# Prologue of a fused attention and two-layer-pair kernel: pooled scores ahead of their turn's transposes, mixing and gathering in two parts, the first g in PSUM, high parts of the weights in another order

## The edit

Seven edits, all in the prologue and in the first steps of the dense part.

1. PE: in the turns in which the pooled units 4 and 5 get their scores, the scores now stand ahead of the transposes of that turn, and most `keep_warm` products go. `scores(6)` stands behind `transposes(4)`, ahead of `transposes(5)`, and no longer between the halves of `hidden(0)` and `hidden(1)`.
2. PE: `mixes` of the pooled units is cut in "main" and "last" (the 16 last queries, only unit 4). Both mains stand first; a new semaphore `mixed_main` counts them. `mixes(4, "last")` waits for `first_heads`.
3. DVE: `gather` of units 4 and 5 is cut in "first" (the piece of the first tile) and "rest". Order now: both firsts, the four `xl` of tile 0, both rests. `top_score(6)` and `maximum(6)` stand ahead of the firsts, and `guard(6)`, `invert(6)`, `normalise(6)` stand behind the rests, ahead of the first g.
4. `place_of_g`: g(0) is in PSUM bank 3 and g(1) over h(1), in place of the tiles `fn`.
5. ACT: `hi_of_out(0, 1)`, `(0, 2)` come ahead of the four `xh`, `exponentials(6)` right behind them, and `hi_of_out(0, 3)` and `hi_of_in(1, ...)` follow one for each step.
6. DVE: the two `lo_of_out` stand in steps 0 and 1 in place of steps 1 and 2.
7. POOL: the last sum for the pooled values (`vd`) stands ahead of the split of w_in.

```diff
@@ -278,7 +278,7 @@
         def place_of_g(s):
-            return fn[s % 2][:, :] if s < 2 else ps[:, h_bank(s), 0:NT] if s < STEPS else rem[s % 2][:, :]
+            return ps[:, 3, 0:NT] if s == 0 else ps[:, h_bank(s), 0:NT] if s < STEPS else rem[s % 2][:, :]
         def o_count(s, j):
             return KC * s + j + 1 if s < STEPS else KC * STEPS + 3 * (s - STEPS) + j + 1
...
@@ -510,7 +510,7 @@
                         mm = nc.tensor.transpose(both_banks(u)[:, n * P:(n + 1) * P], p_u[:, n * P:(n + 1) * P], eye_f)
                 mm.then_inc(transposed, 1)
-            def mixes(u):
+            def mixes(u, part="all"):
                 kind, b, n, hs = UNITS[u]
                 p_t, bank = pt_of(u), banks(u)
                 pe.wait_ge(evacuated, after(u + 1))
@@ -531,15 +531,15 @@
                     else:
                         pe.wait_ge(v_accumulated, 16 + 48 * b)
-                    for h4 in range(4):
+                    for h4 in range(4 if part != "last" else 0):
                         h, p, i = 4 * hs + h4, h4 % 2, head_slot(u, h4)
                         mm = MM(ps[p * D:(p + 1) * D, bank + h4 // 2, 0:QF], vd[:, h * D:(h + 1) * D],
                                 p_t[:, i * P:(i + 1) * P], start=True, stop=False)
-                    for h4 in range(4):
+                    for h4 in range(4 if part != "last" else 0):
                         p, keys, o = h4 % 2, slice(32 * h4, 32 * h4 + QL), last_keys(u)
                         mm = MM(ps[p * D:(p + 1) * D, bank + h4 // 2, 0:QF], vd[keys, DM + hs * D:DM + (hs + 1) * D],
                                 p_t[keys, o:o + P], start=False, stop=True)
-                    if hs == 0:
+                    if hs == 0 and part != "main":
                         def last(h):
                             pair, p = h // 2, h % 2
                             rows = 2 * QL * pair + QL * p
@@ -554,7 +554,7 @@
                                 keys, o = slice(32 * (h % 4), 32 * (h % 4) + QL), last_keys(u) + P
                                 mm = MM(dst, vd[keys, DM + g * D:DM + (g + 1) * D], p_t[keys, o + rows.start:o + rows.stop],
                                         start=False, stop=True)
-                mm.then_inc(mixed, 1)
+                mm.then_inc(*((mixed, 1) if part == "all" else (mixed_main, 1) if part == "main" else (mixed, 2)))
             def hidden(s, parts=range(KC)):
                 m, t, c = s // STEPS, s // FC, s % FC
@@ -562,7 +562,7 @@
                 if s < 2:
                     pe.wait_ge(gathered, after(4))
-                elif s < 4:
+                elif s == 2:
                     pe.wait_ge(g_done, after(s - 2 + 1))
                 elif s < STEPS:
                     pe.wait_ge(gl_done, after(s - 2 + 1))
...
@@ -638,7 +638,7 @@
                         mm.then_inc(o_done, 1)
-            FILL = {0: 7, 1: 2, 2: 6, 3: 1, 4: 1, 5: 0}
+            FILL = {0: 7, 1: 2, 2: 6, 3: 1, 4: 0, 5: 0}
             def next_scores(u):
                 pe.wait_ge(gathered, after(bank_user(u) + 1))
@@ -652,28 +652,29 @@
                     next_scores(k + 1)
                 if 0 <= k - 2:
                     mixes(k - 2)
-                if k == 4:
-
-                    pe.wait_ge(gathered, after(2))
-                    keep_warm(3, 2)
+                if 4 <= k + 1 < FIRST:
+
+                    next_scores(k + 1)
                 if k == 5:
                     pe.wait_ge(gathered, after(3))
-                    keep_warm(4, 6)
+                    keep_warm(3, 6)
                 if 0 <= k - 1:
                     transposes(k - 1)
-                if 4 <= k + 1 < FIRST:
-
-                    next_scores(k + 1)
-            keep_warm(4, 6)
-            mixes(FIRST - 2)
+            scores(FIRST)
             transposes(FIRST - 1)
-            keep_warm(4, 6)
-            mixes(FIRST - 1)
+
+            mixes(FIRST - 2, "main")
+            mixes(FIRST - 1, "main")
+
+            pe.wait_ge(first_heads, after(1))
+            mixes(FIRST - 2, "last")
+
+            pe.wait_ge(gathered, after(4))
+            keep_warm(2, 4)
             hidden(0, range(0, 2))
             hidden(1, range(0, 2))
-            scores(FIRST)
             def attention(place):
                 done, now = unit_at(place, TO_MIX), unit_at(place, 0)
@@ -740,10 +741,7 @@
             def tanh_of_h(s):
                 sc.wait_ge(h_done, after(s + 1))
-                if s in (2, 3):
-                    sc.wait_ge(gl_done, after(s - 1))
-                else:
-                    sc.wait_ge(g_done, after(s - 1))
+                sc.wait_ge(g_done, after(s - 1))
                 nc.scalar.activation(fn[s % 2][:, :], ps[:, h_bank(s), 0:NT], ACT.Tanh).then_inc(f_done, 1)
             def sine_of_r(s):
@@ -787,13 +785,12 @@
                     exponentials(k)
                 if k == FIRST:
                     hi_of_out(0, 0)
-            split_x(0, 0)
-            split_x(0, 1)
+            hi_of_out(0, 1)
+            hi_of_out(0, 2)
+            for kc in range(KC):
+                split_x(0, kc)
+            exponentials(FIRST)
             hi_of_in(1, 0)
-            hi_of_in(1, 1)
-            split_x(0, 2)
-            split_x(0, 3)
-            hi_of_out(0, 1)
             def attention(place):
                 now, turned = unit_at(place, 0), unit_at(place, TO_TRANSPOSE)
@@ -809,13 +806,10 @@
                 tanh_of_h(s + AHEAD)
                 attention(2 * s + 1)
                 g_hi(s + AHEAD)
-                if s == -AHEAD:
-                    exponentials(FIRST)
-                if s in (-1, 0):
+                if s == -2:
+                    hi_of_out(0, 3)
+                if s <= 0:
                     hi_of_in(1, s + 3)
-                if s == 1:
-                    hi_of_out(0, 2)
-                    hi_of_out(0, 3)
...
@@ -912,18 +906,23 @@
                     op = TT(p, scores_of(u)[:, :, :, 0:P], r.broadcast_to([P, nb, k // nb, P]), ALU.mult)
                 op.then_inc(normed, 1)
-            def gather(u):
+            def gather(u, part="all"):
                 b, n = UNITS[u][1:3]
                 bank = banks(u)
-                ve.wait_ge(mixed, after(u + 1))
-
-                ve.wait_ge(gathered, after(u))
+                if part == "first":
+
+                    ve.wait_ge(mixed_main, after(u - 3))
+                    ve.wait_ge(gathered, after(4))
+                else:
+                    ve.wait_ge(mixed, after(u + 1))
+
+                    ve.wait_ge(gathered, after(u))
                 t = (max(e for _, _, _, _, e, _ in PIECES[u]) - 1) // NT
                 if t >= 2:
                     ve.wait_ge(xl_done, after(KC * (t - 1)))
-                for part, p0, p1, a, e, adds in PIECES[u]:
-                    if part == "local":
+                for of, p0, p1, a, e, adds in {"all": PIECES[u], "first": PIECES[u][:1], "rest": PIECES[u][1:]}[part]:
+                    if of == "local":
                         src = ps[:, bank:bank + 2, 0:PAIRS * QW].rearrange("p h (a q) -> p h a q", a=PAIRS)
                         first = b * S + n * QB
                         if e - a == QB:
...
@@ -959,9 +958,7 @@
                                 op = nc.vector.tensor_tensor(dst, dst, src, ALU.add)
                             else:
                                 op = nc.vector.tensor_copy(dst, src)
-                        if u < FIRST and a == 0:
-                            op.then_inc(first_heads, 1)
-                op.then_inc(gathered, 1)
+                op.then_inc(first_heads if part == "first" else gathered, 1)
             def split_x(t, kc):
                 ve.wait_ge(xh_done, after(KC * t + kc + 1))
@@ -1036,23 +1033,30 @@
                 nc.vector.tensor_tensor(two, *pairs_of, ALU.add).then_inc(pair_summed_v, 1)
                 ve.wait_ge(pair_summed_v, after(hf + 1))
                 nc.vector.tensor_tensor(out_of, two[:, :, :, 0], two[:, :, :, 1], ALU.add).then_inc(qk_summed_v, 1)
-            for k in range(-1, FIRST + 2):
-                if 0 <= k - 1 < FIRST:
+            for k in range(-1, FIRST):
+                if 0 <= k - 1:
                     guard(k - 1)
                     invert(k - 1)
                     normalise(k - 1)
                 if 0 <= k - 2:
                     gather(k - 2)
-                if k == FIRST:
-                    split_x(0, 0)
-                    split_x(0, 1)
                 if k + 1 < FIRST:
                     top_score(k + 1)
                     maximum(k + 1)
-            split_x(0, 2)
-            split_x(0, 3)
+            guard(FIRST - 1)
+            invert(FIRST - 1)
+            normalise(FIRST - 1)
             top_score(FIRST)
             maximum(FIRST)
+            gather(FIRST - 2, "first")
+            gather(FIRST - 1, "first")
+            for kc in range(KC):
+                split_x(0, kc)
+            gather(FIRST - 2, "rest")
+            gather(FIRST - 1, "rest")
+            guard(FIRST)
+            invert(FIRST)
```

(22 more changed lines are left out.)

8 lines of the change are left out of this document (4 added, 4 removed).

## What the kernel has to compute

```python
# q, k, v: (4, 8, 576, 64) f32; factor = 4; Sd = 144
q_d, k_d, v_d = mean over groups of 4 positions of q, k, v
out_d = softmax(scale * q_d @ k_d.T) @ v_d               # pooled attention, 144 x 144 for each head
out_up = np.repeat(out_d, factor, axis=2)                # each pooled row back on its 4 positions
mask = np.abs(pos[:, None] - pos[None, :]) < factor      # local attention, 7 keys for each query
out_local = softmax(where(mask, scale * q @ k.T, -1e9)) @ v
x = (out_up + out_local) as (2304 tokens, 512)
h = x @ w_in;   g = h - tanh(h);   x = g @ w_out          # (512, 2048), (2048, 512)
h = x @ w2_in;  g = h * cos(h);    out = g @ w2_out
```

## The kernel as it stood

| | before |
|---|---|
| median of 3 runs | 902.79 us |
| the runs | 899.61 to 903.53 us |
| the profiled execution | 899.96 us, its span 898.2 us |
| busy over the span | PE 885.2 us (99%), PEld 821.9 us, DVE 524.8 us, ACT 359.7 us, POOL 144.4 us |

### Profiler output for the unedited kernel

One profiled execution on the slowest core, in us unless ns is written; L12 is line 12 of the kernel. 1 busy time (PEld: TensorE's weight loads), 2 busy tenths in 40 slices (PEclk: granted clock), 3 DMA queues, 4 the chain that ended last, 5 costly groups with the idle time before them and its releaser, 6 DMA issues.

```text
span 898.2 us, 15484 instructions
## 1 busy us (share of the span) xinstructions
PE 885.2 (99%) x6120; PEld 821.9 (92%) x6120; DVE 524.8 (58%) x1070; ACT 359.7 (40%) x987; POOL 144.4 (16%) x169
## 2 busy tenths in 40 slices
PE   8889999999999999999999999999999999999998
PEld 6789999999999999999999999999998999999997
DVE  5744555455544532332243987777777777777775
ACT  5544343433543432232232443443443543533433
POOL 5777301000200000000289700000000000000000
PEclk9999999999999999999999999999999999999999
DMA  9962049003910200100244301001001000000000
GB/s 321 323 150 104 25 130 205 31 25 132 197 37 25 84 1 1 71 5 32 85 140 140 117 1 36 36 1 36 36 1 35 36 1 1 36 1 1 36 1 35
DMA packets 25464, 60.86 MB, mean 68 GB/s; under 512 B 2224, under 2 KB 5424, under 8 KB 25392
## 3 DMA queue, kind: packets, MB, share of 16 engines
q1 hardware_dynamic: 22656, 50.70, 16.3%
q0 software_dynamic: 2736, 9.18, 5.8%
HBM read 50.43 MB, written 9.44 MB: 67 GB/s over the span
## 4 chain that ended last, share of the span: by engine, by line
PE 97%; DVE 2%; ACT 1%; DMA 0%; issue 0%; SPq 0%
PE ps L588 45%; PE ps L617 22%; PE ps L636 22%; PE ps L525 1%; PE ps L506 1%; PE ps L484 1%; PE ps L478 1%; PE ps L510 1%; PE ps L495 1%; PE ps L536 1%; DMA qk<-qkx_in 0%; PE ps L458 0%; DVE gl L988 0%; DVE ps L862 0%; PE ps L540 0%; PE ps L551 0%
## 5 line engine op out<-in xcount | busy, mean ns | idle before, releaser
L588 PE MATMUL ps<-xh,wi_hi 128*128 128x384 f32 x768 | 261.3, 340 | 0.1
L588 PE MATMUL ps<-xh,wi_lo 128*128 128x384 f32 x768 | 258.0, 336 | 0.0
L588 PE MATMUL ps<-xl,wi_hi 128*128 128x384 f32 x768 | 257.3, 335 | 0.0
L588 PEld LDWEIGHTS ps<-xh,wi_hi 128*128 128x128 f32 x768 | 144.2, 188 | 6.7 <-issue 0.8
L588 PEld LDWEIGHTS ps<-xl,wi_hi 128*128 128x128 f32 x768 | 144.3, 188 | 4.0
L588 PEld LDWEIGHTS ps<-xh,wi_lo 128*128 128x128 f32 x768 | 144.1, 188 | 0.0
L758 ACT ACTIVATE gh<-rem 128x384 fp32r<-128x384 f32 x96 | 50.5, 526 | 213.4 <-PE ps L636 141.9
L981 DVE TENSOR_TENSOR ps<-ps,fn 128x384 f32<-128x384 f32 x94 | 53.0, 564 | 139.1 <-ACT fn L747 139.1
L617 PE MATMUL ps<-gh,wo_hi 128*128 128x384 f32 x384 | 131.7, 343 | 2.5 <-DVE wo_lo L974 2.5
L617 PE MATMUL ps<-gl,wo_hi 128*128 128x384 f32 x384 | 128.5, 335 | 0.0
L617 PE MATMUL ps<-gh,wo_lo 128*128 128x384 f32 x384 | 128.4, 334 | 0.0
(11 more groups left out here) (121 smaller groups left out, 1069.5 us busy)
## 6 DMA issues: line engine op xcount, KB each, us to landing
qk<-qkx_in SPq DMA_DIRECT2D x20, 512.0 KB, 5.0
wi_raw<-w_in_in SPq DMA_DIRECT2D x32, 256.0 KB, 4.2
wo_raw<-w_out_in SPq DMA_DIRECT2D x8, 1024.0 KB, 7.3
qkd<-qkf_in POOLq DMA_DIRECT2D x9, 640.0 KB, 6.4
vb<-vx_in SPq DMA_DIRECT2D x20, 256.0 KB, 3.6
y_between<-stage SPq DMA_DIRECT2D x6, 768.0 KB, 4.5
x<-y_between SPq DMA_DIRECT2D x6, 768.0 KB, 4.8
out<-stage SPq DMA_DIRECT2D x18, 256.0 KB, 2.0
```

Source lines behind the costliest of these rows:

```text
L588: mm = MM(ps[:, h_bank(s), 0:NT], w, xx[:, kc, :], start=(n == 0), stop=(n == last))
```

## Timing with the edit

The edit saved 1.1% of the run time.

| | before | after |
|---|---|---|
| median, the runs | 902.02 us (4 runs, 899.61 to 903.53) | 891.90 us (4 runs, 891.43 to 892.52) |
| ratio after to before | | 0.9891, 95% interval 0.9866 to 0.9915 |
| profiled execution, its span | 899.96 us, 898.2 us | 891.43 us, 889.6 us |

The change makes the kernel about 9.8 us faster (1 - 0.9891 of 902 us). The two profiled executions differ by less, 8.5 us. The windows of after, in the columns of the earlier trace rows, show the two long holes of the first 56 us gone: from 33 to 48 us PE works 14.86 of 15.00 us.

A forecast was written before the change was run, and what follows sets the result against it. PE was taken as full from 56.24 us on, so only its work or holes before count. Terms of 8.1 us off the 902.79 us median gave 894.7 us (forecast 893.3 to 895.8, whole range 891.4 to 898.6 us).

The forecast's parts named there:

- The sum: Time by which `contract(2)` starts earlier: 2.3 + 1.2 + 2.1 + 2.5 = 8.1 us, to about 48.1 us.
- The start: Start of PE's dense part: earlier scores of unit 5 move it from 32.88 to 30.6 us, 2.3 us gained.
- `scores(6)`: Out of PE's dense part: 1.08 us of scores and about 0.2 us of changes saved, 1.2 us.
- The cover: In PE's prologue `scores(6)` replaces zeroed products, so it costs nothing there; without that cover it would cost 1.1 us.
- The first g in PSUM: On DVE: the first `gl` falls from 2.80 to 0.56 us, ending PE's wait for normalised unit 6; 2.1 us.
- High and low parts: Of w_out, made sooner on ACT and DVE: `contract(2)` no longer waits for the low part; 2.5 us.
- rival 1: DVE's port wait against POOL returns at `xl` or `wo_lo`: 896.5 us for one, 898.4 us for both; chance 0.17.
- Rival 3: `hidden(4)` waits for POOL's low parts of w_in if over 3.8 us late; 8 us late gives 898.9 us; chance 0.06.
- Rival 4: With zeroed products gone, PE's clock falls into the dense part: slower by over 0.5%, up to 909 us; chance 0.02.

The follow-up runs named there:

- scores behind: The changed kernel with the scores of units 4 and 5 back behind the transposes of their turn: 892.52 us, ratio to before 0.9902.
- whole gathers: The changed kernel with the mixes and gathers of units 4 and 5 in one piece each: 894.47 us, ratio to before 0.9926.
- unit 6 inside: The changed kernel with unit 6's scores, mask, maximum, exponentials and normalising back at their old places: 894.90 us, ratio to before 0.9931.
- unit 6 moved alone: The kernel before with only unit 6's scores, mask, maximum, exponentials and normalising moved earlier, g still in SBUF: 900.18 us, ratio 0.9989.
- before again: The kernel before with a constant that nothing uses, the same instructions, for a second profile: 902.81 us, ratio 1.0023.
- g in PSUM alone: The kernel before with only the first two g moved to PSUM and the two waits that go with it: 900.45 us, ratio 0.9983.
- high parts alone: The kernel before with only the high parts of w_out made sooner and DVE's two low parts in steps 0 and 1: 898.30 us, ratio 0.9946.
- POOL waits: The changed kernel without two zeroed products ahead of `hidden(0)`, POOL's last two low parts of w_in waiting for `xl`: 892.16 us, ratio to before 0.9894.

## Afterwards

### Why the prediction was right, and where not

**The sum.** 8.1 us were forecast to `contract(2)`; counted from unit 1's transposes it is 8.19 us (40.82 to 32.63 us by the table), and 8.42 us in the timelines. The profiled execution was forecast at 891.9 us and took 891.43 us. The median of 891.90 us lies in the whole range, 0.5 us above its lower end, but 1.4 us under the forecast's own stretch (893.3 to 895.8 us, chance 0.66): the order of the code was forecast well, the rest of the gain was not forecast (the clock, below).

**The start**: 2.3 us forecast, 2.33 measured (17.46 to 15.13 us). The places were right too: the first gathers at 27.43 us (forecast 27.5), `xl` at 29.50 us (29.7), the start at 30.32 us (30.6) with the port's loss as a gap behind the first k chunk, 0.46 us from one start to the next (30.67 to 31.13 us) where 0.17 us is usual. That the order of the scores carries 2.1 us of it is shown by the run with the scores behind. That the split carries 1.9 us as well is shown by the run with whole gathers: the two don't add up to the 2.33 us, in the profiles each is needed for nearly all of it. The prediction worked out only the chain from the scores and took the split along.

**`scores(6)`**: 1.2 us forecast; 1.3 us came back in the dense part in the run with unit 6 inside (1.08 us of scores and 0.2 us of changes). The cover that the prediction gave it in the prologue is not whole: without it there, and without the mask and maximum ahead of the gathers, the dense part started 0.46 us earlier.

**The first g in PSUM** is the step that failed: "2.1 us, all of the wait". Alone it gives 0.6 us, and in the changed kernel it gives nothing. The step took the instruction ahead of the normalising for its only cause. Just behind it stood a second one: the exponentials of unit 6, whose last sum ACT read out until 41.30 us, 0.7 us ahead of the end of the long `gl` (42.04 us). That distance, and not the whole wait, is what the edit was worth. The prediction had the nearest rows: the tanh behind the exponentials starts at 41.09 us. What ended PE's wait for good is edit 5 with edits 1 and 3, the unit's whole chain ahead of the first g; the run with unit 6 moved alone shows it. The sum came out right by luck in this term: it counted the hole once, and another edit of the same change closed it.

**High and low parts**: 2.5 us forecast, 2.6 us in both directions. The low part on DVE took 1.23 us beside POOL, `gather(6)` still came in time, and rival 1 cost 0.3 us in `xl` and nothing there.

**Rival 3** came nearer than its chance says. POOL's low parts of w_in were taken as done at about 42 us; they ended at 44.53 us, since POOL waited 2.25 us for the load of the pooled values, whose landing had been taken as unchanged. Of the 3.8 us of slack 1.2 us were left.

**Rival 4, the clock**, was told as a danger of the change only, from the new gaps. The clock did matter, on the other side: it was the kernel before that fell, behind the holes which the change removes. The forecast took the first profile's 1.00 for the state of all executions. The 58 executions of before that ran beside these kernels:

| mean granted clock | executions | mean time |
|---|---|---|
| 1.000 | 17 | 899.70 us |
| 0.998 | 25 | 901.28 us |
| 0.996 | 9 | 902.91 us |
| 0.994 | 7 | 904.60 us |

Each 0.002 costs 1.6 to 1.7 us, and the low stretches in the profiles cost about as much each: 1.46 us in before again (7.25 less 5.79 us), 1.56 us in g in PSUM alone (6.99 less 5.43 us). The mean of the 58 is 901.47 us, 1.8 us over the 1.000 group; filling the holes takes all executions to 899.3 to 900.0 us. So the 9.8 us are about 7.8 us by order (899.70 us less the 891.94 us mean of after; 8.2 us in the profiles) and about 1.8 us of clock; the last 0.3 us come from the four runs of before in the result, whose mean (901.80 us) is that much over the 58. The split is not sharp: the four runs of after show mean clocks of 0.998 to 1.000 and 1.1 us of spread that doesn't follow them. That clock is a part of its own is shown by the filled holes; how often each hole makes the clock fall is not known from one profile for each kernel. The forecast median, 894.7 us, was too high by this part: it carried the 2.8 us between before's profiled execution and its median over to the new kernel, and most of that was clock.

The Trainium skill ("TensorE: Matmul & The Clock Gate", section on the clock gate) says that the gate passes half or all of the pulses by how busy the array has been, and that when it switches differs from run to run. By this rule the trace agrees: 0.50 or 1.00, and the same hole (2.08 and 2.11 us) with and without the fall.

### What to carry to other kernels

A wait ends with the last of its conditions: before an edit is credited with a whole wait, look for the condition that comes second, here 0.7 us ahead of the last, and price the edit at the distance between them. A hole on PE, in this kernel, costs its length and, in some executions, a stretch at half clock behind it; compare the mean clock of the executions before splitting a difference of medians, and fill a hole that can't be closed, as long as the products end before it does. Where the executions of a kernel spread more than those of its neighbour (3.9 us before and 1.1 us after, 0.8 us with the holes filled), the spread itself can say something of its holes. And a profile that is compared in pieces needs a look at what else is in a piece: a wait for another engine just behind the point from which it is counted hid 0.46 us here.

### What the runs showed of the hardware

- A hole of 2.1 us on PE was followed by a granted clock of 0.50 in some profiles (before again, high parts alone, whole gathers) and by 1.00 in others (before). In before again the hole of 2.81 us was followed by 1.00. In POOL waits, the last kernel, the clock was 0.50 behind an idle time of 0.66 us, while after, with three waits of 0.7 us in its prologue, stayed at 1.00.
- With 12 and 13 products of a zeroed tile in its two holes the kernel before had a granted clock of 1.00 behind both and a mean clock of 0.999 or more in all twelve executions. The 13 went to an accumulator that was still open, to which a zeroed tile adds nothing.
- The port of DVE and POOL: the same `gl` from two SBUF tiles took 2.80, 2.86 and 3.49 us with POOL at work, and 0.56 us with POOL waiting for a DMA. Four `xl` took 1.96 us behind POOL's split of w_in, 2.51 to 3.23 us beside its end.
- The sum of an exponential is read out by ACT in a record of its own (0.13 to 0.26 us), and the instruction that waits for the sums started behind the last of these (41.03 and 41.06 us in g in PSUM alone), not behind the last exponential.
- The first 15 us vary by up to 2.6 us between executions, with the granted clock shown as 1.00: two of the mask products took 0.76 us in the profile of before and 0.47 us in its second profile. What makes them vary is not shown.
